# Divisors by a reduction over (sum, 1e-9), and two weight tiles' low parts moved to the next unit in three pieces

### What is the reference?

```python
# q, k, v: 2 batches x 8 heads x 768 positions x 64
scores = np.where(is_sink | in_window, scale * q @ k.T, -1e9)
a = np.exp(scores - max(scores))
a = a / (sum(a) + 1e-9)
x = heads_side_by_side(a @ v)                      # 1536 tokens x 512
h = x @ moe_w_in                                   # 512 x 2048
g = (a0 + a1*h + a2*h**2 + a3*h**3) / (1 + |b0|*|h| + |b1|*h**2 + 1e-6)
x = g @ moe_w_out                                  # 2048 x 512
h = x @ moe2_w_in
out = (h / (1 + exp(-1.702 * h))) @ moe2_w_out
```

### Which lines change?

DVE's addition of 1e-9 to the two sums of a step becomes a reduction over pairs: a new tile `se` holds beside every sum the constant 1e-9, which POOL sets once, ACT writes its sums there, and DVE adds each pair and writes the divisors where they were before. The low part of weight tile 0 moves from steps 4 and 5 of unit 2 to steps 0, 1 and 2 of unit 3, and that of tile 1 from unit 4 to unit 5; the second of the two instructions is cut in two halves.

```diff
+        se = place("se", [P, RING, 2, 2])
...
+            g.memset(se[:, :, :, 1:2], 1e-9).then_inc(eps_set, 1)
             g.memset(m_far[:, :], 0.0).then_inc(consts, 1)
...
+            def w_low_part(job, i):
+
+                slot = job % 2
+                half, c0, c1 = ((0, 0, DM), (1, 0, HALF), (1, HALF, DM))[i]
+                if i == 0:
+                    pool.wait_ge(w_hi, job + 1)
+                op = g.tensor_tensor(W[:, half, job, LO, c0:c1], stage[:, slot, half * DM + c0:half * DM + c1],
+                                     W[:, half, job, HI, c0:c1].bitcast(F32), ALU.subtract)
+                if i == 2:
+                    op.then_inc(w_lo, 1)
...
                     if u or n:
                         normalise(*divmod(NQ * u + n - 1, NQ))
-                    if u in W_UNITS and n in (4, 5):
-                        w_low(W_UNITS.index(u), n - 4)
+                    if u - 1 in W_UNITS and n < 3:
+                        w_low_part(W_UNITS.index(u - 1), n)
...
                     sc.activation(pr, pr, ACT.Exp, bias=st[:, NB, r, h:h + 1], scale=-1.0,
-                                  accum_out=st[:, SM, r, h:h + 1]).then_inc(exp_done, 1)
+                                  accum_out=se[:, r, h, 0:1]).then_inc(exp_done, 1)
...
                 dve.wait_ge(exp_done, 2 * gs + 2)
-                ve.tensor_scalar(st[:, SM, r, :], st[:, SM, r, :], 1e-9, None, ALU.add).then_inc(sum_eps, 1)
+                if gs == 0:
+                    dve.wait_ge(eps_set, 1)
+                ve.tensor_reduce(st[:, SM, r, :], se[:, r, :, :], mybir.AxisListType.X, ALU.add).then_inc(sum_eps, 1)
```

More of the change, by code:

```diff
@@ L221, in attention_and_two_mlps @@
         exp_done = sem("exp_done")
+        eps_set = sem("eps_set")
         sum_eps = sem("sum_eps")
```

### What does the profiler show before the change?

The page is one execution under the profiler, slowest core; times in us unless marked ns, Lnnn a source line. Parts: engine busy times, 40 slices in busy tenths (PEclk is TensorE's granted clock), DMA queues, the critical chain, the costliest instruction groups (busy, mean ns, idle before and its releaser), DMA issues.

```text
span 634.5 us, 10742 instructions
## 1 busy us (share of the span) xinstructions
PE 624.9 (98%) x3677; PEld 540.6 (85%) x3677; DVE 481.4 (76%) x976; ACT 424.9 (67%) x822; POOL 365.7 (58%) x406
## 2 busy tenths in 40 slices
PE   8999999999999999999999999999999999999998
PEld 6788888888888888888888889999999999989896
DVE  7899999798888888888888875486854676744443
ACT  5998999888886866667789876455453545443431
POOL 6767757454440000000247868998988899988840
PEclk9999999999999999999999999999999999999999
DMA  6735343233330000000111122121214121222101
GB/s 150 183 75 120 88 97 94 66 101 100 100 97 4 1 1 1 1 16 18 35 51 50 51 67 84 34 68 33 67 34 134 35 66 39 63 104 63 34 1 68
DMA packets 81575, 39.51 MB, mean 62 GB/s; under 512 B 42864, under 2 KB 75888, under 8 KB 81520
## 3 DMA queue, kind: packets, MB, share of 16 engines
q1 hardware_dynamic: 79744, 38.29, 21.6%
q10 hardware_dynamic: 1776, 0.52, 0.3%
HBM read 35.13 MB, written 3.15 MB: 60 GB/s over the span
## 4 chain that ended last, share of the span: by engine, by line
PE 90%; DVE 4%; POOL 3%; issue 2%; ACT 1%; POOLq 0%; DVEq 0%; ACTq 0%
PE bank L634 29%; PE bank L635 28%; PE bank L636 28%; POOL probs L569 2%; DVE probs L1271 1%; PE bank L685 1%; PE bank L647 1%; POOL v_pad L584 1%; DVE PT L1256 1%; PE bank L686 1%; DVE qk_t L1237 1%; POOL W L502 0%; PE bank L738 0%; DVE X L1291 0%; ACT probs L1000 0%
## 5 line engine op out<-in xcount | busy, mean ns | idle before, releaser
L509 POOL TENSOR_TENSOR W<-wo_st,W 128x512 fp32r<-128x512 f32 x16 | 20.8, 1299 | 143.7 <-ACT W L1112 143.7
L634 PE MATMUL bank<-XS,WR 128*128 128x256 f32 x336 | 95.0, 283 | 0.0
L636 PE MATMUL bank<-XS,WR 128*128 128x256 f32 x336 | 95.0, 283 | 0.0
L635 PE MATMUL bank<-XS,WR 128*128 128x256 f32 x336 | 95.0, 283 | 0.0
L634 PE MATMUL bank<-W,G 128*128 128x512 f32 (+1 forms) x193 | 75.4, 391 | 0.0
L635 PE MATMUL bank<-W,G 128*128 128x512 f32 (+1 forms) x193 | 75.3, 390 | 0.0
L634 PE MATMUL bank<-X,W 128*128 128x512 f32 x192 | 75.0, 391 | 0.0
L636 PE MATMUL bank<-W,G 128*128 128x512 f32 (+1 forms) x193 | 74.9, 388 | 0.0
L634 PE MATMUL bank<-G,W 128*128 128x512 f32 x192 | 74.8, 390 | 0.0
L636 PE MATMUL bank<-X,W 128*128 128x512 f32 x192 | 74.7, 389 | 0.0
L635 PE MATMUL bank<-G,W 128*128 128x512 f32 x192 | 74.7, 389 | 0.0
(11 more groups left out here) (151 smaller groups left out, 1801.8 us busy)
## 6 DMA issues: line engine op xcount, KB each, us to landing
stage<-in_moe_w_in_dram SPq DMA_DIRECT2D x64, 256.0 KB, 2.9
stage<-in_moe_w_out_dram SPq DMA_DIRECT2D x16, 256.0 KB, 3.0
wo_st<-in_moe_w_out_dram SPq DMA_DIRECT2D x16, 256.0 KB, 2.7
q_nat<-in_q_dram SPq DMA_DIRECT2D x48, 64.0 KB, 2.2
v_nat<-in_v_dram SPq DMA_DIRECT2D x16, 192.0 KB, 3.0
k_nat<-in_k_dram SPq DMA_DIRECT2D x42, 64.0 KB, 2.3
out_dram<-out SPq DMA_DIRECT2D x5, 256.0 KB, 3.6
out_dram<-h SPq DMA_DIRECT2D x3, 256.0 KB, 3.2
```

The lines of the kernel that those rows point to most:

```text
L509: g.tensor_tensor(W[:, 1, f, LO, :], wo_st[:, f % 2, :], W[:, 1, f, HI, :].bitcast(F32), ALU.subtract).then_inc(wo_lo, 1)
L634: pe.matmul(o, wh, mh, start=start, stop=False, skip_group_check=skip)
L635: pe.matmul(o, wh, ml, start=False, stop=False, skip_group_check=skip)
L636: return pe.matmul(o, wl, mh, start=False, stop=stop, skip_group_check=skip)
```

### What were the times without the change?

| what | value |
|---|---|
| time, median of 3 runs | 636.82 us (636.05 to 639.09) |
| profiled execution, own time | 636.26 us |
| its span in the profile | 634.5 us |
| TensorE (PE) busy | 624.9 us, 98% |
| DVE busy | 481.4 us, 76% |
| ACT busy | 424.9 us, 67% |
| POOL busy | 365.7 us, 58% |
| granted TensorE clock | 1.00 over the span |

### What was predicted before the run?

TensorE was taken to bound nearly all of the span. About 2.0 us from its two gaps plus 0.5 us for the reduction made 2.5 us off 636.8, so 634.3 us, range 632.4 to 636.2.

### Faster or slower?

The edit hardly moved the run time (-0.33%).

The changed kernel took 634.83 us, the median of 22 runs (634.3 to 637.23), against 636.92 us for the kernel before, measured again in 22 runs (636.05 to 639.09). The ratio is 0.9967, with a 95% interval from 0.9957 to 0.9976: 2.1 us less, a third of a per cent, and clear of the noise.

The account below looks back on a forecast made before the run.

Parts of the forecast that it names:

- POOL is what is late there: Middle of units 2 and 4: of 4.00 us TensorE was busy 2.98, POOL 3.94; POOL's low parts make the probabilities late.
- That gives back 1.02 us twice: Units 2 and 4: moving the low parts to the next unit's steps 0 to 2 gains about 2.0 us.
- The 0.5 us for the reduction: DVE, 48 steps: some 4 us freed, counted as 0.5 us because TensorE mostly does not wait for DVE.
- as if it sometimes stood behind POOL's work: DVE's addition of 1e-9: 155 ns at best, 928 at worst, 241 on average, read as sometimes waiting behind POOL.
- 0.15 us for the reduction: DVE's divisors: a reduction of four elements should take no more than about 0.15 us; one of 192 took 332 ns.
- the 4 us freed on DVE: DVE over 48 steps: the cheaper reduction in place of the addition frees some 4 us.
- the lag of three steps hides: POOL, steps 0 to 2 of the next unit: about 2.3 us of work against a 2.2 us step, hidden by the lag.
- The strongest way to the other side: Units 3 and 5: pieces meet DVE's X, query and key low parts; TensorE loses about 1 us each, nothing gained, 638.5 us.

### Why was the prediction right, and where its reasons were not?

The prediction was 634.3 us (632.4 to 636.2), most likely within half a per cent, and 634.83 us was measured: time, side and range were right. Its sum was of two terms that were taken to add: 1.02 us twice for the move of the weight tiles' low parts out of steps 4 and 5 of units 2 and 4, and 0.5 us for the cheaper making of the divisors. The total holds, the terms don't.

The main cause of the measured 2.1 us is that TensorE's two gaps of 1.02 us, in units 2 and 4, are closed and not opened again elsewhere. It takes both parts of the change: the move takes POOL's lateness out of units 2 and 4, and the reduction keeps DVE from being held up behind the moved pieces. With the move alone, the addition with a constant kept, the kernel took 637.03 us (ratio 0.9996, 0.9985 to 1.0006); with the reduction alone, the low parts left where they were, 636.69 us (ratio 1.0001, 0.9989 to 1.0014); with both, 0.9967.

- "POOL is what is late there": right. With the reduction alone TensorE still stood still for 1.00 and 1.04 us in 4 us each, with POOL busy for 3.94 and DVE no longer full.
- "That gives back 1.02 us twice": this is the step that failed, for the move by itself. I counted POOL's time in the new place and not what its instructions do to DVE. In the old place the additions were held up too (0.50 and 0.93 us in unit 2), but while TensorE waited for POOL anyway. In the new place the pieces held up three additions in a row, to 0.88, 0.60 and 0.56 us where a free one takes 0.17. DVE was full, its low part of the probabilities came late, and TensorE lost 1.06 us in unit 3 and 1.06 in unit 5, as much as the move gave back.
- The 0.5 us for the reduction was wrong in kind. The row of the additions (155 ns at best, 928 at worst) was read rightly, "as if it sometimes stood behind POOL's work", and 0.15 us for the reduction was right (152 ns), though the row it was taken from, 332 ns for 192 elements, gives no such figure for four. But the 4 us freed on DVE were treated as a small saving spread over 48 steps. A load spread evenly costs next to nothing: with every reduction done twice the kernel took 635.08 us. What counts are the held additions in units 3 and 5, some 1.5 us in three steps of each: without them the move gains 2.1 us, with them nothing.
- That "the lag of three steps hides" a step of about 2.3 us on POOL: right. Even with the second low part in one piece, so that two steps in a row are that long, the kernel took 634.80 us.
- The strongest way to the other side was close to the truth: "the reciprocals come late and TensorE loses about 1 us in each of units 3 and 5". That is what the move alone does, 1.06 us each. But it was blamed on the X and the query and key low parts that DVE has in those steps, which the kernel after has as well without a loss, and its price was taken on top of "nothing gained". The loss came from the held additions, and their replacement is the other half of the change.

The two errors cancelled: the move was credited with what needs both, and the reduction with too little. That the total held was in part luck: by the same working the move alone would have been forecast 2.0 us faster and the reduction alone 0.5, and neither gained anything that could be measured.

### What carries over to other kernels?

When one instruction of a group lasts over five times as long as the others, set its end beside the ends of the other engines' instructions before moving anything: equal ends show a hold, and a hold goes with the work that causes it. Work moved into slack on its own engine must be priced on the engine that it holds up, too. And when two parts of a change touch two engines of the same chain, time each alone: here each alone gained nothing that could be measured, and both together 2.1 us.

### What did the runs show of the hardware?

A DVE instruction on 128x2 elements can be held up until GpSimd's running instruction ends, and the hold shows as its duration and not as a wait. The addition with a constant ended 0.03 us after GpSimd's difference of two tiles (48.74 after 48.71, 50.95 after 50.93, 53.38 after 53.35), and a plain addition of two inputs in SBUF was held alike (0.84, 0.60 and 0.54 us). It doesn't take two inputs on GpSimd: a copy held the addition with a constant until 0.02 us after its end (53.82 after 53.80), and scalings, with one tile and a factor for each partition, held it too (55.11 after 55.09). The reduction of four elements per partition never took over 158 ns in 48 steps of the kernel after, and it met the same pieces there: one began at 49.06 us, with a difference running from 48.61 to 49.90, and took 0.15. The reciprocal never took over 168 ns in any of these kernels: in the kernel before, one began at 46.26 us, with a difference running from 45.67 to 46.69, and took 0.15. The Trainium skill, "SBUF — State Buffer", section "Who interferes with whom", says that DVE and GpSimd share one pair of SBUF ports, which is lent to one of them for a whole instruction; that on this chip `tensor_scalar` may take it and a DVE instruction with two SBUF inputs contends with a GpSimd one that reads SBUF; and that `tensor_reduce` never contends. These traces agree on which instructions are held and for how long, by the numbers above; the ports themselves they do not show.

The hold is as long as what is left of the GpSimd instruction, so its length matters as much as its place. With the weight pieces as copies of 0.62 and 0.40 us in place of differences of 1.28 and 0.73 us, the additions near them took 0.16 to 0.20 us and the kernel 634.92 us, though the addition with a constant had stayed.
